# Attention pairs written out in a straight program in place of a hardware loop of four pairs

### Which function is being tuned?

```python
def _attn_ref(q, k, v):                       # (4, 8, 576, 64)
    scores = scale * np.matmul(q, k.transpose(0, 1, 3, 2))
    rel = pos[:, None] - pos[None, :]
    slopes = 2.0 ** (-8.0 * (np.arange(H) + 1) / H)
    bias = slopes[:, None, None] * (-np.abs(rel))[None, :, :]
    mask = (rel >= 0) & (rel < 128)
    scores = np.where(mask, scores + bias[None], -1000000000.0)
    attn = np.exp(scores - np.max(scores, axis=-1, keepdims=True))
    attn = attn / (np.sum(attn, axis=-1, keepdims=True) + 1e-09)
    return np.matmul(attn, v)

x = attn_out.transpose(0, 2, 1, 3).reshape(2304, 512)
logits = x @ w_gate + modality_bias[modality_id]      # 8 experts
e_idx = np.argmax(logits, axis=1)
for e in range(8):
    mask = e_idx == e
    out[mask] = gate_w[mask, None] * (np.maximum(x[mask] @ w1[e], 0.0) @ w2[e])
h = ((out @ v1) * (out @ v2)) @ v3
return h @ w_out
```

### Which lines change?

The three engines that run through `all_pairs` get the 16 pairs written out one after another. Every value that depended on the loop's register (the values waited for, and the index of the pair in `ds(p, 1)`) becomes a constant. What the engines compute, in what order, and which semaphores they wait for stays as it is, pair by pair. The loops of GpSimd and of the DMA queues are not touched.

```diff
         def all_pairs(eng, one_pair):
 
 
-            one_pair(0, 0, 0, None, True, False)
-            with eng.Fori(0, PAIRS // 4 - 1) as it:
-                for n in range(1, 5):
-                    one_pair(it * 4 + n, it * 2 + n // 2, n % 2, (n - 1) % HP, False, False)
-            for p in range(PAIRS - 3, PAIRS):
-                one_pair(p, p // 2, p % 2, (p - 1) % HP, False, p == PAIRS - 1)
+            for p in range(PAIRS):
+                one_pair(p, p // 2, p % 2, (p - 1) % HP if p else None, p == 0, p == PAIRS - 1)
```

### What does the profiler show before the change?

One profiled execution on the slowest core, in us unless ns is written; L12 is line 12 of the kernel. 1 busy time (PEld: TensorE's weight loads), 2 busy tenths in 40 slices (PEclk: granted clock), 3 DMA queues, 4 the chain that ended last, 5 costly groups with the idle time before them and its releaser, 6 DMA issues.

```text
span 715.4 us, 14349 instructions
## 1 busy us (share of the span) xinstructions
PE 696.7 (97%) x4606; PEld 570.9 (80%) x4607; DVE 303.2 (42%) x806; ACT 191.8 (27%) x515; POOL 201.3 (28%) x222
## 2 busy tenths in 40 slices
PE   8999998999999999999999999999999999999995
PEld 5777786887788888888888898888888888888884
DVE  5888888854845444444445432112111211121110
ACT  5988988231230000000021231112012111201200
POOL 6565443375252000000055122222122212221221
PEclk9999999999999999999999999999999999999999
DMA  6574432497543000000013242001100200010001
GB/s 180 206 265 161 156 119 68 178 333 213 188 155 124 21 18 26 16 28 15 29 75 133 75 148 89 0 1 74 44 0 0 88 29 0 0 44 16 1 15 46
DMA packets 28883, 60.36 MB, mean 84 GB/s; under 512 B 7856, under 2 KB 8368, under 8 KB 28336
## 3 DMA queue, kind: packets, MB, share of 16 engines
q1 hardware_dynamic: 20304, 35.08, 14.8%
q10 hardware_dynamic: 5632, 15.34, 6.1%
q0 software_dynamic: 2912, 9.48, 3.5%
HBM read 44.12 MB, written 11.57 MB: 78 GB/s over the span
## 4 chain that ended last, share of the span: by engine, by line
PE 91%; ACT 3%; DVE 2%; issue 1%; DMA 1%; SPq 0%; POOL 0%; DVEq 0%; ACTq 0%; POOLq 0%
PE bank4and L1233 5%; PE bank0and L1233 5%; PE bank4and L1234 5%; PE bank4and L1235 5%; PE bank6and L1233 5%; PE bank0and L1234 5%; PE bank2and L1535 5%; PE bank2and L1536 5%; PE bank2and L1534 5%; PE bank0and L1235 5%; PE bank6and L1235 5%; PE bank6and L1234 5%; PE bank0and L1535 4%; PE bank0and L1536 4%; PE bank0and L1534 4%; PE bank2and L1241 4%
## 5 line engine op out<-in xcount | busy, mean ns | idle before, releaser
L592 POOL TENSOR_TENSOR wall<-stage,wall 128x2048 f32 (+1 forms) x8 | 36.8, 4604 | 178.7 <-ACT wall L788 150.8
L1206 DVE TENSOR_TENSOR ab_sb<-a_sb,bank2and 128x512 f32<-128x512 f32 x32 | 22.0, 688 | 152.3 <-PE bank2and L1536 152.3
L620 POOL TENSOR_TENSOR abT_lo<-ab_sb,abT_hi 128x512 fp32r<-128x512 f32 x32 | 41.0, 1281 | 134.3 <-ACT abT_hi L825 134.3
L678 ACT ACTIVATE prob<-neg_s,neg_max 128x256 f32<-128x256 f32 (+2 forms) x160 | 74.3, 472 | 3.5 <-DVE neg_max L918 3.5
L821 ACT ACTIVATE a_sb<-bank0and 128x512 f32<-128x512 f32 x32 | 19.1, 598 | 183.0 <-PE bank0and L1536 183.0
L1233 PE MATMUL bank0and<-wall,sx_hi 128*128 x152 | 61.2, 403 | 0.8 <-DVE sx_lo L1108 0.8
L1233 PE MATMUL bank4and<-wall,hT_hi 128*128 x152 | 59.5, 392 | 1.6 <-DVE hT_lo L1127 0.8
L1235 PE MATMUL bank0and<-wall,sx_lo 128*128 x152 | 59.4, 391 | 0.0
L1234 PE MATMUL bank0and<-wall,sx_hi 128*128 x152 | 59.3, 390 | 0.0
L1235 PE MATMUL bank4and<-wall,hT_lo 128*128 x152 | 59.2, 390 | 0.0
L1234 PE MATMUL bank4and<-wall,hT_hi 128*128 x152 | 59.2, 389 | 0.0
(11 more groups left out here) (259 smaller groups left out, 1452.3 us busy)
## 6 DMA issues: line engine op xcount, KB each, us to landing
stage<-in_moe_w ACTq DMA_DIRECT2D x12, 1024.0 KB, 5.4
x_cur<-x_sorted SPq DMA_DIRECT2D x28, 256.0 KB, 2.6
v_sb<-in_v SPq DMA_DIRECT2D x16, 320.0 KB, 3.8
qT<-in_q SPq DMA_DIRECT2D x14, 320.0 KB, 2.9
kT<-in_k SPq DMA_DIRECT2D x14, 320.0 KB, 3.5
row_landed<-in_moe_w SPq DMA_DIRECT2D x8, 512.0 KB, 4.9
y_cur<-y_sb SPq DMA_DIRECT2D x4, 1024.0 KB, 4.7
wout_sb<-in_moe_w_out SPq DMA_DIRECT2D x4, 512.0 KB, 6.2
```

The costliest lines, as they stand in the source:

```text
L592: return pool.tensor_tensor(wall[:, ds(lo_at, CH)], stage[j % 2], wall[:, ds(hi_at, CH)].bitcast(F32), ALU.subtract)
L620: pool.tensor_tensor(abT_lo[:, f, cols], ab_buffers(b, f)[1], abT_hi[:, f, cols].bitcast(F32), ALU.subtract).then_inc(ab_lo_done, 1)
L678: act.activation(prob[u][0:rows, 0:nk], neg_s[u % 5][0:rows, 0:nk], ACT.Exp, scale=-1.0, bias=neg_max[0:rows, u:u + 1], accum_out=rowsum[j ...
L1206: dve.tensor_tensor(ab, a, bank[2 + f % 2][:, 0:tiles_of(b) * P], ALU.mult).then_inc(ab_ready, 1)
```

### How fast was the old version?

| | before |
|---|---|
| median of 3 runs | 717.03 us |
| time of the profiled execution | 717.16 us |
| span of its profile | 715.4 us |
| TensorE matmuls busy | 696.7 us (97%), x4606 |
| TensorE weight loads busy | 570.9 us (80%), x4607 |
| VectorE busy | 303.2 us (42%), x806 |
| ScalarE busy | 191.8 us (27%), x515 |
| GpSimd busy | 201.3 us (28%), x222 |
| chain that ended last | TensorE 91%, ScalarE 3%, VectorE 2%, issue 1%, DMA 1% |

### Faster or slower?

About level: a run takes 0.36% more time than it did.

The changed kernel takes 720.46 us (median of 10 runs, 717.77 to 722.10), the kernel before beside it 717.85 us (10 runs, 716.72 to 719.39): a ratio of 1.0036, 95% interval 1.0022 to 1.0050. It is slower, by 2.6 us. The profiled execution took 720.26 us, with a span of 718.4 us.

The account below looks back on a forecast made before the run. The attention was taken as bound by a chain between TensorE and ScalarE, once per pair. Saving 0.5 us of register work and 0.14 us of back edges, about 0.6 us, gave 717.03 - 0.6 = 716.4 us, range 714.9 to 718.2.

Parts of the forecast that it names:

- A written-out pair takes 0.04 us less.: In the attention: a pair takes 7.10 us written out against 7.14 in the loop, saving 12 x 0.04 = 0.5 us.
- The back edge costs 0.07 us.: In the attention loop: pair 8 to 9 took 7.21 us; removing two back edges saves 2 x 0.07 = 0.14 us.
- Everything after starts from the attention's end, so 0.6 us reach the end.: After the attention: TensorE carries the rest, so the saved 0.6 us reaches the end, 717.03 - 0.6 = 716.4 us.
- The strongest way to be slower is one fetch stall of 1 us in each added pair, 724 us.: Eight added pairs: fetching unrepeated code stalls about 1 us each, about 724 us; chance of slower by over 0.2%: 0.16.
- 717.03 us, within 714.9 to 718.2.: Whole kernel: base time 717.03 us before the change; changed kernel forecast 716.4 us, 8 in 10 between 714.9 and 718.2.

### Why was the prediction wrong?

The main cause of the measured slowdown lies before the pairs that the forecast compared. With the written-out code TensorE's program is longer, and early loads take longer to land: the gate's weights, for which TensorE waits in pair 0, take a median of 4.9 us over five profiles, against 4.3 in four with TensorE's loop and no added code or load. That costs in two ways. The start of pair 1 moves by as much as the load is late (in five profiles alike in clock its product with V came 4.3 to 4.5 us after the end of the pause, wherever that lay between 11.1 and 12.4 us), and a delay of 0.6 us eats the whole saving. And more runs have a second stretch at the lower granted clock, after a pause of 1.0 us in pair 15, or a longer first one after the pause in pair 0. A second stretch cost 1.3 to 1.9 us in the five profiles that have it. Judged by a mean clock of 0.993 or less over the span, 16 of 22 runs of the changed kernel were of that kind, against 38 of 87 of the kernel before.

Three changes to the programs bear this out. With unused products on TensorE in both pauses the loop took 716.06 us and the written-out program 716.19 us. With the loop kept and one small load issued ahead of the weights, which landed 1.3 us later, the kernel took 719.89 us against 718.63 us (ratio 1.0026, 1.0006 to 1.0047), and 10 of 12 runs were of the low kind. With code that is never executed added to the loop it took 719.67 us (1.0025, 1.0007 to 1.0043), and 9 of 12 were.

- **"A written-out pair takes 0.04 us less."** Right. Undisturbed pairs take 7.09 to 7.10 us written out, 7.14 in the loop, and TensorE's own loop decides it: with only VectorE and ScalarE written out they stay at 7.14. With both pauses filled the way from pair 1 to the last product took 108.06 us in place of 108.53. In other profiles it drowns: from pair 2 to the last product the written-out kernel took 101.8 us in one profile and 100.0 in the next, the loop 101.0. What varies there is single pairs of 7.3 to 8.0 us that wait for VectorE's rows or ScalarE's copies, in both programs. The 0.8 us that the changed kernel lost between pairs 2 and 7 in its first profile is most likely that; the next profile of the same kernel lost nothing there.
- **"The back edge costs 0.07 us."** Right in size, as far as the traces go. The 7.21 us from pair 8 to 9 recurs in all five other profiles with TensorE's loop. Written out, the same step took 7.10 us in the two profiles with a filled pause and 7.18 and 7.19 in the two without, so the edge is worth 0.02 to 0.11 us. The Trainium skill, in Runtime: NRT & Kernel Launch, section Instruction fetch mechanics, says that a taken branch to code outside the pages at hand stalls the engine for a fetch, and that kernels prefer full unrolling for it. The traces show an edge at about 0.07 us here, so there was next to nothing for the unrolling to win.
- **"Everything after starts from the attention's end, so 0.6 us reach the end."** This is the step that failed. It took all outside the pairs as fixed, and so put two terms at nothing. One is the start of the pairs: with the pauses filled pair 1 began 0.52 us later in the written-out program, which eats the 0.47 us saved, and without the filling 1.2 us later in the two profiles that are alike in speed and clock. The other is TensorE's clock, at 1.3 to 1.9 us for each further stretch at the lower level. In the page of the kernel before, the row of clock digits is all nines, but its first slice mixes 1.00 with 0.63 between 12 and 16 us.
- **"The strongest way to be slower is one fetch stall of 1 us in each added pair, 724 us."** The direction came true and the mechanism did not. More code was fetched (28 packets against 22 on the larger queue) with no pair longer for it. The same section of the Trainium skill says that straight-line fetching stays mostly hidden; the trace agrees, with 7.09 us for a fresh pair. What differed was the landing of data loads.
- **"717.03 us, within 714.9 to 718.2."** The base came from three runs that lay within 0.9 us. Over 87 more runs the kernel before went from 714.8 to 720.7 us, with medians of 717.82 to 718.63 us in the three series, and the profiles of these programs show none, one or two low stretches in a run. A range of 3.3 us for the changed kernel was narrower than the kernel's own scatter. Run again, the change cost 1.3 us (ratio 1.0022, 1.0005 to 1.0039) and not 2.6, so about 1.3 to 2.6 us is what can be said.

The Trainium skill, in TensorE: Matmul & The Clock Gate, section What's actually happening, says that the throttled state is the default and activity releases it. The durations agree: in the kernel before, four products of 256 columns took 1.06 us at 4.73 us and 0.65 us at 7.58 us. The rows of the granted clock do not show this rise; they read 1.00 from the start.

Four things stay open. Why a longer program makes the first loads slower was not isolated: where code and inputs lie in memory was not varied by itself. With TensorE alone written out the weights landed late too (4.8 us), yet that kernel took the time of the kernel before, 718.19 against 718.23 us; its interval reaches only to 1.0017, so it fits a small price and not one of 2.6 us. The counts of low runs (16 of 22 against 38 of 87) rest on a coarse average. And why the lower clock should return more often in pair 15, over 100 us after a later load, no run shows. The longer pause did not make the stretch in pair 0 longer (3.4 us after pauses of 2.17, 3.21 and 3.53 us), and the one stretch of 6.8 us followed a pause of 1.65 us.

### What carries over to other kernels?

Price a change of control flow by neighbouring iterations, as here, but then look at what else the longer or shorter program touches: the landing times of the first loads, and the first pause that they end. Where TensorE pauses early in a stage, as for 2.2 us here, compare products of one shape before and after the pause; if they double in length, a few unused products in the pause are worth more than the loop's overhead (the loop gained 0.22% from seven of them). When the effect sought is 0.1%, three runs of the base are not enough, and a kernel with such pauses should have them filled in both versions before the two are compared.

### What did the runs show of the hardware that was not expected?

- After pauses of 1.00 and 0.31 us in pair 15, about 1 us of work apart, the granted clock fell to 0.50 for about 3.4 us in five profiles (1.3 to 1.9 us of time). In four others with the same pauses it stayed at 1.00.
- The clock also took unequal times to come back: 6.8 us at the lower level in the first profile of the changed kernel, about 3.4 us in every other such stretch of the profiles before the end of TensorE's work.
- In pair 0 the clock fell after single pauses of 1.65 to 3.53 us in six profiles, and stayed at 1.00 after one of 1.32 us. Where seven unused products ran in the pause, it stayed at 1.00 too, with up to 1.77 us of it still idle.
- With code that is never executed appended to TensorE's program, a 320 KB load in the first 14 us landed after 5.6 us in place of 5.0, and the 8 KB loads of the gate's weights after 4.7 in place of 4.3, with one packet of code fetched in that time in either program. That is one profile of each. In the five profiles with TensorE's pairs written out the large load took 5.2 to 6.0 us, in four with the loop and no added code or load 5.0 or 5.1.
